# Dense products in halves in a unit's last stage, parts of the norm moved, and TensorE multiplying the identity in three waits of the routing

## The diff under test

In the units: the turns of the r features (PE_SLOT's r0 to r3) come one dense group later, the last two dense groups of a unit are cut into halves (up0, up1, down0, down1), which stand between the turns of the features and of the keys, ScalarE's inverse root is cut into two words (root1, root2), and some of VectorE's pieces of the norm and the diagonal change places. Between the blocks: the wait for the last stores of the dense result goes from the end of the first block to GpSimd ahead of its first gather; the modality bias of each token is worked out in VectorE's tail of the first block. In the routing: the plan of experts per step is worked out behind the placing matrices, token numbers and gates are placed in one pass of products of 64 columns, not two of 32, TensorE multiplies the identity by itself 24, 38 and 18 times in three places, and two register loads stand ahead of a wait.

```diff
-PE_PREP = "tot r0 r1 r2 r3 pre q0 q1 q2 q3 k0 k1 k2 k3 tot1"
-PE_SLOT = ("1 w0 up w1 down 2 w2 up w3 down 3 w4 up r0 r1 down 4 w5 up pre r2 r3 down 5 w6 up 6 w7 "
-           "q0 q1 down 7 q2 q3 k0 k1 w8 up k2 k3 keys0 keys1 keys2 keys3 down cross0 cross1 state0 state1 tot out0 out1")
+PE_PREP = "tot pre r0 r1 r2 r3 q0 q1 q2 q3 k0 k1 k2 k3 tot1"
+PE_SLOT = ("1 w0 up w1 down 2 w2 up w3 down 3 w4 up down 4 w5 up pre r0 r1 down 5 w6 up r2 r3 6 w7 down0 q0 q1 down1 q2 q3 7 "
+           "k0 k1 w8 up0 k2 k3 up1 keys0 keys1 down0 keys2 keys3 down1 cross0 cross1 state0 state1 tot out0 out1")
-ACT_SLOT = ("w0 p2 w1 soft x1 w2 p3 squares w3 soft double w4 p4 soft r0 r1 x3 w5 pre p5 r2 r3 soft "
-            "root w6 b6 spread soft w7 q0 q1 b7 q2 q3 k0 k1 offset w8 k2 k3 x5 p1 keys0 keys1 keys2 keys3 soft "
-            "cross0 cross1 tot y0 y1")
+ACT_SLOT = ("w0 p2 w1 soft x1 w2 p3 w3 soft squares w4 p4 double soft x3 root1 w5 p5 pre r0 r1 soft root2 w6 r2 r3 soft b6 w7 "
+            "q0 q1 q2 q3 b7 k0 k1 spread x5 w8 k2 k3 keys0 keys1 keys2 keys3 p1 soft offset cross0 cross1 tot y0 y1")
-DVE_SLOT = ("1 P1 m1 soft n2 2 P2 m2 soft n3 3 P3 m3 soft n0 4 P4 m4 soft apply "
-            "5 P5 m5 soft featq featk 6 m6 7 m7 soft n1 c1 c2 c3 c4 c5 diag state0 state1")
+DVE_SLOT = ("1 P1 m1 soft n2 2 P2 m2 soft n3 3 P3 m3 soft n0 4 P4 m4 soft apply 5 P5 m5 soft featq featk 6 m6 n1 7 m7 soft "
+            "c1 c2 c3 c4 c5 state0 state1 diag")
...
-        near = sb("near", [P, 2, 2, NR])
+        near = [sb(f"near{i}", [P, 2, 2, NR]) for i in range(2)]
...
-                sp.wait_ge(x2_out, 16 * NT + 16)
                 sp.wait_ge(small_in, 32)
...
-            def down(n, j, par, m):
+            def down(n, j, par, m, halves=(0, 1)):
-                pe.wait_ge(g_ready, n + 1 + FREE)
-                if j == 0:
-                    wait(pe, x2_ready, m * 2 + FREE)
-                for f2 in range(2):
+                if 0 in halves:
+                    pe.wait_ge(g_ready, n + 1 + FREE)
+                    if j == 0:
+                        wait(pe, x2_ready, m * 2 + FREE)
+                for f2 in halves:
                     for t in range(2):
                         mm = pe.matmul(acc[t][:, 0:DM + NE], gT[:, par, f2 * TP + t * P:f2 * TP + (t + 1) * P],
                                        w_out_sb[:, 2 * j + f2, :], start=(j == 0 and f2 == 0),
                                        stop=(j == FG - 1 and f2 == 1))
-                mm.then_inc(g_used, 1)
+                if 1 in halves:
+                    mm.then_inc(g_used, 1)
...
             def tail():
                 for n in range((B - 1) * PB * FG + FG - LAG, B * PB * FG + 1):
                     softplus(n - 1, (n - 1) % 2)
+                    if n == (B - 1) * PB * FG + FG:
+                        bias_of_tokens()
...
             pool.wait_ge(cleared, 2)
+            pool.wait_ge(x2_out, 16 * NT + 16)
...
+            def keep_warm(n):
+                for x in range(n):
+                    pe.matmul(px[:, 0:P], ident[:, :], ident[:, :], start=True, stop=True)
+
             pe.sem_inc(step_done, 1)
+            keep_warm(24)
             pe.wait_ge(made, 9)
             pe.wait_ge(chosen_ready, 1)
             flat = chosen[:, :, :].rearrange("p e n -> p (e n)")
             pe.matmul(pc[:, 0:NE * NT], earlier[:, :], flat, start=True, stop=True)
             pe.matmul(pc[:, 256:256 + NE * NT], ones[:, :], flat, start=True, stop=True).then_inc(counted, 1)
-            for part in range(2):
-                pe.wait_ge(worth_ready, part + 1)
-                for n in range(NT):
-                    if part == 0 and n % ROWS_AT == 0:
-                        pe.wait_ge(rows_ready, n // ROWS_AT + 1)
-                    mm = pe.matmul(po[part][:, 0:32], at_row[:, n, :], worth[:, part, n, :], start=(n == 0),
-                                   stop=(n == NT - 1))
-                mm.then_inc(placed, 1)
+            keep_warm(38)
+            pe.wait_ge(worth_ready, 2)
+            for n in range(NT):
+                if n % ROWS_AT == 0:
+                    pe.wait_ge(rows_ready, n // ROWS_AT + 1)
+                mm = pe.matmul(po[0][:, 0:64], at_row[:, n, :], worth[:, n, :, :].rearrange("p o s -> p (o s)"),
+                               start=(n == 0), stop=(n == NT - 1))
+            mm.then_inc(placed, 1)
+            keep_warm(18)
             pe.wait_ge(plan_ready, 1)
...
-                if x == 0:
-                    pe.wait_ge(x_taken, i + 1)
                 place = pe.value_load(which_i[0:1, bass.ds(i, 1)], min_val=0, max_val=RING - 1)
                 if x == 0:
                     need = pe.value_load(loads_i[0:1, bass.ds(i, 1)], min_val=1, max_val=NE)
                     pe.wait_ge(loaded, need)
+                    pe.wait_ge(x_taken, i + 1)
...
-            link(nc.vector.tensor_add(logits[:, :], logits[:, :], t1[:, :]))
+            link(nc.vector.tensor_add(logits[:, :], logits[:, :], token_bias[:, :]))
...
-            link(nc.vector.tensor_scalar(done_i[:, :], tiles_upto[:, :], 1.0, None, ALU.add))
...
-            link(nc.vector.tensor_add(wrap[:, :], wrap[:, :], which[:, :]))
             link(nc.vector.tensor_sub(base[:, :], tiles_upto[:, :], tiles[:, :]))
-            nc.vector.tensor_copy(which_i[:, :], wrap[:, :]).then_inc(plan_ready, 1)
...
+            nc.vector.tensor_mul(worth[:, :, 1:2, :].rearrange("p n o s -> p n (o s)"), at_tile[:, :, :],
+                                 view(gate, 0, [[1, NT], [0, 32]])).then_inc(worth_ready, 1)
             for n0 in range(0, NT, ROWS_AT):
                 nc.vector.tensor_tensor(at_row[:, n0:n0 + ROWS_AT, :], view(low_f, n0, [[1, ROWS_AT], [0, P]]),
                                         view(column, 0, [[0, ROWS_AT], [1, P]]), ALU.is_equal).then_inc(rows_ready, 1)
...
+            link(nc.vector.tensor_scalar(done_i[:, :], tiles_upto[:, :], 1.0, None, ALU.add))
...
+            nc.vector.tensor_copy(which_i[:, :], wrap[:, :]).then_inc(plan_ready, 1)
```

More of the change, by code:

```diff
@@ L201, in attention_and_dense @@
 def attention_and_dense(nc, q, k, v, a_re, a_im, w_in, w_out, w_gate, modality_id, bias, x2_dram, logits, ident, ids,
-                        bias_sb):
+                        bias_sb, token_bias, x2_sb, x2_out):
     with ExitStack() as ctx:
@@ L269, in attention_and_dense @@
         small_in = sem("small_in")
+        bias_step = sem("bias_step")
         a_in = sem("a_in")
@@ L595, in inverse_root, with inverse_of_root @@
                 act.preload_act_table_set("natural_log_exp_and_others")
+            def inverse_of_root(b, u):
+                g = b * UB + u
                 act.wait_ge(inv_step, g * 3 + 1)
@@ L681, in spread @@
                         attn[mine, :, :, :].rearrange("p h q (c x) -> p (h q c) x", c=NC)[:, :, blk * BLK:(blk + 1) * BLK],
-                        near[mine, :, :, :].rearrange("p h q (c x) -> p (h q c) x", c=NC), ACT.Copy)
+                        near[u % 2][mine, :, :, :].rearrange("p h q (c x) -> p (h q c) x", c=NC), ACT.Copy)
                 copy.then_inc(spreaded, 1)
@@ L768, in stages @@
                             squares_of(*third)
-                    elif word == "root":
+                    elif word == "root1":
                         if third:
                             inverse_root(*third)
+                    elif word == "root2":
+                        if third:
+                            inverse_of_root(*third)
                     elif word == "offset":
@@ L808, in _ @@
             inverse_root(0, 0)
+            inverse_of_root(0, 0)
             inverse_offset(0, 0)
-            for i, word in enumerate(pre[3:], 3):
+            for i, word in enumerate(pre[4:], 4):
                 if word in ("tot", "tot1"):
@@ L960, in down, with up @@
                                        stop=(j == FG - 1 and f2 == 1))
-                mm.then_inc(g_used, 1)
[L963 to L971, removed]
+                if 1 in halves:
+                    mm.then_inc(g_used, 1)
+            def up(n, j, par, p, arrived, halves=(0, 1)):
+                if 0 in halves:
+                    if arrived is not None:
+                        pe.wait_ge(weights_in, 48)
+                        pe.wait_ge(y_in, arrived)
+                    wait(pe, g_ready, n - 1 + FREE)
+                    if isinstance(n, int) and n == 1:
+                        pe.wait_ge(wt_ready, 1)
+                for f2 in halves:
                     for kk in range(KD):
@@ L975, in up @@
                                        xT[:, kk, p * TP:(p + 1) * TP], start=(kk == 0), stop=(kk == KD - 1))
-                mm.then_inc(h_done, 1)
+                if 1 in halves:
+                    mm.then_inc(h_done, 1)
             def compose(f):
@@ L996, in stages @@
                 for word in words:
-                    if word == "up":
+                    halves = (int(word[-1]),) if word[:-1] in ("up", "down") else (0, 1)
+                    if word[:2] == "up":
```

(70 more changed lines are left out.)

13 lines of the change are left out of this document (1 added, 12 removed).

## The program it belongs to

```python
def _attn_ref(q, k, v, a_re, a_im):            # 4 batches, 8 heads, 768 steps, head size 48
    mag = np.sqrt(a_re * a_re + a_im * a_im)
    scale = np.minimum(mag, 0.999) / (mag + 1e-06)
    a_re_n, a_im_n = (a_re * scale, a_im * scale)
    for t in range(S):
        new_re = ar * S_re - ai * S_im
        new_im = ar * S_im + ai * S_re
        kv = np.einsum('bhd,bhe->bhde', k[:, :, t], v[:, :, t])
        S_re, S_im = (new_re + kv, new_im)
        y[:, :, t] = np.einsum('bhd,bhde->bhe', q[:, :, t], S_re)

def _moe_ref(x, w_in, w_out):                  # the dense part: 3072 x 384, 2048 hidden
    h = x @ w_in
    g = np.maximum(h, 0.0) + np.log1p(np.exp(-np.abs(h)))
    return g @ w_out

def _moe2_ref(x, modality_id, w_gate, modality_bias, w1, w2):   # 8 experts, 384 -> 1024 -> 384
    logits = x @ w_gate + modality_bias[modality_id]
    e_idx = np.argmax(logits, axis=1)
    probs = np.exp(logits - logits.max(-1, keepdims=True))
    probs /= probs.sum(-1, keepdims=True) + 1e-09
    gate_w = probs[np.arange(N), e_idx]
    for e in range(E):
        mask = e_idx == e
        out[mask] = gate_w[mask, None] * (np.maximum(x[mask] @ w1[e], 0.0) @ w2[e])
```

## The kernel as it stood

| what | value |
|---|---|
| time, median of 3 (lowest to highest) | 1486.47 us (1483.46 to 1487.24) |
| profiled execution: its time, its span | 1488.83 us, 1487.1 us |
| TensorE busy, VectorE busy, ScalarE busy, share of the span | 85%, 58%, 45% |
| attention and dense units, 262 to 1010 us: TensorE busy, granted clock | 663.41 of 748 us, 0.96 |
| one unit, 522 to 583 us: TensorE busy, granted clock | 53.34 of 61 us, 0.92 |
| last dense product of the first block ends | 1068.05 us |
| first instructions of the second block | 1071.54 us |
| routing and first expert products, 1065 to 1115 us: granted clock by tens of us | 0.79, 0.50, 0.50, 0.50, 0.50 |
| same, 1115 to 1145 us | 0.82, 0.83, 1.00 |
| expert steps, from one to the next | 11.5 us, granted clock 1.00 |

### Profiler output for the unedited kernel

The page is one execution under the profiler, slowest core; times in us unless marked ns, Lnnn a source line. Parts: engine busy times, 40 slices in busy tenths (PEclk is TensorE's granted clock), DMA queues, the critical chain, the costliest instruction groups (busy, mean ns, idle before and its releaser), DMA issues. The chain is left out here.

```text
span 1487.1 us, 29219 instructions
## 1 busy us (share of the span) xinstructions
PE 1257.7 (85%) x10413; PEld 877.2 (59%) x10414; DVE 867.3 (58%) x1513; ACT 662.7 (45%) x1233; POOL 415.8 (28%) x483
## 2 busy tenths in 40 slices
PE   1247879889889888898898898999769999999997
PEld 0136756656667566566676666777555555555554
DVE  6877887887787777877877875511231222222221
ACT  4364575685775755756757755533200110011000
POOL 2236326336246143262461440000001111111111
PEclk9855568999999999999999999999959999999999
DMA  3602202202203021121131110000158231010000
GB/s 90 208 17 65 49 17 65 49 29 65 56 21 76 18 61 33 36 73 43 34 76 34 33 44 1 21 19 11 63 208 297 100 110 37 25 35 25 24 16 4
DMA packets 124747, 85.09 MB, mean 57 GB/s; under 512 B 86056, under 2 KB 118902, under 8 KB 124240
## 3 DMA queue, kind: packets, MB, share of 16 engines
q1 hardware_dynamic: 120656, 74.00, 17.6%
q0 software_dynamic: 3968, 9.45, 2.0%
HBM read 70.63 MB, written 10.81 MB: 55 GB/s over the span
## 5 line engine op out<-in xcount | busy, mean ns | idle before, releaser
L973 PE MATMUL ph<-xT,w_in_sb 128*128 128x256 f32 x1152 | 287.2, 401 | 0.2 <-DVE gT L1202 0.2
L958 PE MATMUL acc<-w_out_sb,gT 128*128 128x392 f32 x768 | 271.3, 497 | 0.0
L1153 DVE TENSOR_TENSOR feat<-feat,decay 96x1536 f32<-96x1536 f32 x112 | 208.0, 1857 | 107.4 <-PE sc L885 83.7
L973 PEld LDWEIGHTS ph<-xT,w_in_sb 128*128 128x128 f32 x1152 | 224.8, 201 | 37.4 <-issue 0.8
L389 POOL TENSOR_TENSOR scan<-total 128x252 f32<-128x252 f32 (+2 forms) x90 | 89.0, 989 | 529.5 <-ACT total L631 519.6
L1460 ACT ACTIVATE hid<-p 128x512 f32<-128x512 f32 x62 | 37.0, 597 | 354.9 <-PE pht L1512 251.1
L958 PEld LDWEIGHTS acc<-w_out_sb,gT 128*128 128x128 f32 x768 | 143.2, 192 | 84.2 <-issue 2.1
L1502 PE MATMUL p<-ring,xgT 128*128 x372 | 173.6, 604 | 4.6 <-issue 4.6
L1523 PE MATMUL po<-ring,hidT 128*128 x496 | 165.2, 486 | 0.7 <-DVE hidT L1649 0.7
L1523 PEld LDWEIGHTS po<-ring,hidT 128*128 128x128 f32 x496 | 91.9, 190 | 58.9 <-issue 1.4
L390 POOL TENSOR_TENSOR scan<-total 128x252 f32<-128x252 f32 (+2 forms) x90 | 117.2, 1303 | 0.0
(11 more groups left out here) (188 smaller groups left out, 1968.4 us busy)
## 6 DMA issues: line engine op xcount, KB each, us to landing
ring<-in_moe_w SPq DMA_DIRECT2D x16, 1536.0 KB, 12.3
ra<-in_a_re SPq DMA_DIRECT2D x32, 144.0 KB, 2.9
ra<-in_a_im SPq DMA_DIRECT2D x32, 144.0 KB, 3.0
rq<-in_q SPq DMA_DIRECT2D x32, 144.0 KB, 2.9
rk<-in_k SPq DMA_DIRECT2D x32, 144.0 KB, 3.0
rows<-in_q SPq DMA_DIRECT2D x64, 72.0 KB
rows<-in_k SPq DMA_DIRECT2D x64, 72.0 KB
vt<-in_v SPq DMA_DIRECT2D x64, 72.0 KB, 2.3
```

The costliest lines, as they stand in the source:

```text
L958: mm = pe.matmul(acc[t][:, 0:DM + NE], gT[:, par, f2 * TP + t * P:f2 * TP + (t + 1) * P], w_out_sb[:, 2 * j + f2, :], start=(j == 0 and f2 ...
L973: mm = pe.matmul(ph[par][:, f2 * TP:(f2 + 1) * TP], w_in_sb[:, kk, (2 * j + f2) * P:(2 * j + f2 + 1) * P], xT[:, kk, p * TP:(p + 1) * TP], ...
L1153: nc.vector.tensor_mul(both, both, factor).then_inc(updated, 1)
```

## Measured

Change in run time: -4.2%.

The changed kernel takes 1423.33 us (median of 4 runs, 1418.45 to 1427.58) against 1485.53 us in the same series: a ratio of 0.9581, with a 95% interval of 0.954 to 0.9621. It is 62.2 us faster. The profiled execution has a span of 1418.2 us against 1487.1. That is 68.9 us less, 6.7 more than by the medians, since the profiled execution of the kernel before (1488.83 us) was slower than its median and that of the changed kernel (1419.95 us) faster.

The account below looks back on a forecast made before the run. TensorE was taken to bound both places, with one chain alone leading to the first expert product in the routing. 1486.5 us less 22 (routing) and 16 (units) gave 1448 us, likely between 1434 and 1465.

Parts of the forecast that it names:

- the units' term: Units of the first block: half products in TensorE's gaps save 1.2 us in each of 13 units with dense work, 16 us.
- the dependent chain is not shortened: Units: half products fill gaps between turns, but ScalarE and VectorE are 75% and more busy there and the chain stays as long.
- three gaps: Units, between turns: TensorE idles 1.81, 0.89 and 0.85 us on ScalarE's copies; half products of 1.4 us can stand there.
- The fallen clock: Units, dense product after the gaps: it runs at a fallen clock, 3.69 instead of 2.86 us; counted within the units' 16 us.
- The routing's terms: Between the blocks to the first expert products: shortening the one chain, with the clock held, takes some 22 us off.
- foretold 1.7: Start of second block: it had waited for the last stores to land; without that about 1.7 us go.
- 1.3 as foretold: Routing, ahead of the choice: the bias steps go to a tail with idle VectorE, saving 1.3 us.
- 1.2 as foretold: Routing, ahead of the placing: the plan leaves the chain (2.2 us), the gates' 0.95 us product enters it, saving 1.2.
- 5.2 for 5.5: Routing, first turn: it had stood behind the gates' half of the placing though the gather had landed; 5.5 us go.
- the counting term: Routing: the counting products at full clock save 0.8 us.
- The condition of the prediction: Routing: the some 22 us come if the identity products keep the clock at 1.00 through the waits.
- The strongest way to the other side: Units: new waits for r, q and k turns, clock falling more often; 3 us lost in 13 units would end at 1503 us.

## Looking back

### Why the prediction was wrong

The sum was 22 us from the routing and 16 us from the units, 1448 us with a range from 1434 to 1465. Measured were 1423.33 us. The direction was right, the size was not, and the step that failed is the units' term: "I count 1.2 us for each of 13 units with dense work: 16 us". The units gave 45.5 us by the medians (1468.81 us with all their orders put back, 1423.33 as changed) and 48 us by the traces: some 3.5 us a unit where 1.2 were counted.

The main cause of the measured outcome is the order of the small pieces on ScalarE (the inverse root cut in two and its table loads a stage earlier, the spread of the near scores behind the copies of q and k) together with the turns of the r features one dense group later. With those two alone, the dense products whole and where they were and VectorE's order as before, the kernel took 1429.99 us, 38.8 us less than with all orders put back. Which of ScalarE's pieces counts most was not parted. In the old order ScalarE did the root with two table loads (some 5.3 us), the blocks of an attention level (1.3 us), a spread (2.1 us) and a softplus (1.9 us) one behind the other. The first q features were turned from 379.68 us on, and their copy started at 385.38 us. TensorE, with two banks for turns, then idled for some 1.9 and 0.9 us. In the changed kernel the copy starts 1.8 us after the turn and not 5.7, and TensorE's waits for these copies went from 35.2 to 13.7 us in eleven units.

The prediction took that idle time as a gap to be filled with half products, and said that "the dependent chain is not shortened". The rows ahead of the copies say otherwise: the copies were late because of what stood in ScalarE's queue. The change moves these pieces to other places in that queue, and that shortens the chain. ScalarE's moves alone gave 16.7 us and the later r turns alone nothing, but the second on top of the first 22.2. ScalarE's moves had made the doubled decay (an operand of the r turns) later, from 12.2 to 19.8 us of TensorE's waits in eleven units, and the r turns a group later took that wait away. By themselves they took it away too, but set the decay copies behind the root (10.1 us) and brought a wait for GpSimd's totals (2.0 to 15.4).

The half products, on which the prediction had put the 16 us, were worth 21.6 us on the old order and nothing on the new (1423.33 us with them, 1421.17 without). That 21.6 is near 16 is in part luck. The prediction named three gaps, all waits for ScalarE's copies. Of these the halves by themselves filled only the third, the one for the key copies (11.0 us in eleven units), and one that it had not named, for VectorE's q features (13.0 us); the waits for the feature copies stayed at 34.4 us, where they had been 34.6. The moves take away the waits that the halves filled, so the halves are not where this kernel's gain came from. Of the rest, setting a whole dense product ahead of the q turns, with the last q turns ahead of the last attention level, gave 11.0 us; TensorE's wait for the q features, 2.7 us in eleven units without it, was gone, and the rest of the 11.0 is not accounted for. VectorE's own moves gave 6.6 us beside ScalarE's and none once the r turns were later: a wait for GpSimd's scan, 18.1 us in eleven units, came in place of the one for the state, 17.2.

The fallen clock was counted once a unit, 3.69 for 2.86 us in the dense product behind the turns, and that much is borne out: the 792 records of the up products, the same in count and shape, went from 202.16 to 190.33 us in eleven units, 1.1 us a unit. This went with ScalarE's moves: all kernels with them have 188.8 to 191.5 us there, all without 201.4 to 202.4, the one with the half products alone among them. In all, the eleven units lost 39.9 us, of which 21.5 were idle time and 18.4 busy time. So the busy time by itself, 1.7 us a unit, outweighs the 1.2 us that the prediction gave to both.

The routing's terms held in the main, by the traces. The second block starts 0.99 us behind the last copy, not 2.53 (1.5 us, foretold 1.7). From there to the choice it is 4.29 us and not 5.63 (1.3 as foretold). The placing starts 9.38 us after the counts are read, not 10.58 (1.2 as foretold). From the placing's start to its result read it is 5.6 us instead of 10.5 (4.9 for 5). From that to the first turn 4.86 instead of 10.02 (5.2 for 5.5), from the turn to the first expert product 1.8 instead of 3.2. The first twelve expert products take 5.41 us for 7.90 (2.5 for 2.7), and the six after them 2.84 for 4.14 (1.3 for 1.4), with a gap of 0.87 ahead of them for 2.24 (1.4 for 1.3). Only the counting term was wrong: 0.8 us were to be gained, but the first group of identity products ran until 1027.73 us, with the choice made at 1026.39, and the counts came 2.0 us after the choice where it had been 1.8. The sum by the traces is 20.9 us for 22. By the medians of the kernel with the units' orders put back it is 15.7, by its ratio 12 to 21, so the routing may have given less than the traces say; that is too little to matter for the miss of 25 us.

The condition of the prediction, that identity products hold the clock at 1.00 through the waits, was met in the changed kernel. It is not safe: in the kernel with the units' orders put back, with the same identity products, the granted clock was 0.50 from 1098 to 1101 us and the first twelve expert products took 7.11 us, not 5.41. Without the identity products the granted clock was 0.50 (1.2 GHz) from 1027 to 1057 us and the stretch behind the first block 6.8 us longer (4.5 us by the medians of the whole time). The Trainium skill's page TensorE: Matmul & The Clock Gate, section "What's actually happening", has an idle array at 1.2 GHz and a busy one at 2.4 GHz; the trace agrees, with 10.47 against 5.54 us for the same 48 records.

Of the table loads, the trace shows 1.28 us each, with the next function 0.01 to 0.02 us behind. The Trainium skill's page ScalarE: Activation LUTs, section "What ACT_TABLE_LOAD costs", gives 1283 ns for the load and about 1380 ns for a drain with each switch. The trace agrees with the first; the second is not seen in it: the softplus before ends at 374.75 us, the load runs from 374.77, the root starts at 376.07. The measurement decides here, and the root's four instructions with their two loads are some 5.3 us in all.

The strongest way to the other side was that TensorE would wait longer for the r, q and k turns. It did not come: in eleven units the waits for the doubled decay ahead of the r turns (11.3 us), for the q features (13.2) and for the key copies (11.0) are gone. Others came up elsewhere: the one for GpSimd's totals, directly ahead of the r turns, went from 2.0 to 23.3 us, and one for ScalarE's crossed scores is new with 13.9. They were less than what was taken away.

### What to carry to other kernels

When a bottleneck engine idles on another engine's short instruction, look at what that engine did in the time before: if its rows have no idle time in brackets, the short instruction waited in a queue, and reordering that queue can be worth more than filling the gap (38.8 us here, with the r turns, against 21.6). Price an order by the waits that it creates as well as those it ends, and test moves in combination: here one move was worth nothing alone and 22 us on top of another, and the filling of gaps was worth 22 us on the old order and nothing on the new.

### What was not expected of the hardware

Products that compute nothing are worth time: 160 records of the identity in three waits took 5.6, 8.7 and 4.2 us of an idle TensorE and kept the granted clock at 1.00, for 6.8 us of the end. The first group overran its wait, so that the counting products began 1.2 us after the choice; at the full clock that they then had, the counts were still read only 0.17 us later than without any identity products. The three groups are no warrant: with the same ones, and the units' orders put back, the granted clock was 0.50 from 1098 to 1101 us, in the first twelve expert products.

In these kernels it was the place of a wait, and not the sum of idle time, that the busy time of the up products went with. With ScalarE's moves and 7 us less idle time in eleven units (83.3 to 76.0) the up products took 12 us less (201.52 to 189.10); with the half products alone and 16 us less idle time (67.1) they took no less (202.39). With the r turns alone later, idle time fell by 6 us and busy time rose by 7.

A fixed chain on an engine with little to do can become the next limit. In one unit GpSimd's scan of the totals took 25.0 us in the kernel with the orders put back (344.96 to 370.00 us) and 25.5 in the changed one (333.52 to 358.99). TensorE was ready for its result 24.9 us after the scan's start there and 22.8 us here, and with the r turns alone later, which no longer stand ahead of that turn, already after 23.3 us. So in these units the wait grew because TensorE came sooner, not because the scan was slower. Why the idle time of the whole is least without the half products (53.9 us, with them 61.4) was not isolated.
